# A three-stage kernel: the logit table stored row by row, an expert's side work moved to other places, and a new order behind the last attention tile

## The chip, the cores and the metric

The kernel runs on one core of a Trainium2 chip, and the metric is the device time in microseconds, start to end of one execution. The core has five engines that run their own instruction streams and wait for each other by semaphores: TensorE (PE in the rows; its weight loads are PEld), VectorE (DVE), ScalarE (ACT), GpSimd (POOL) and SyncE (SP, which here only issues transfers). Sixteen DMA engines move data between DRAM and on-chip memory.

## The reference, cut to what matters

Three stages run one after the other on 3072 tokens of width 384 (4 batches, 768 positions, 8 heads of 48). The core of it:

```python
# 1 linear attention, per batch and head
y[t] = r[t] @ (state + (u*k[t]) outer v[t]);  state = w*state + k[t] outer v[t]
# 2 top-1 mixture of 8 experts, only for tokens with x @ w_skip > 0
e = argmax(x @ w_gate);  g = softmax(x @ w_gate)[e]
x[tok] = x[tok] + g * (relu(x[tok] @ w1[e]) @ w2[e])
# 3 soft mixture, 32 slots (4 for each of 8 experts)
logits = x @ phi                              # 3072 x 32
d = softmax(logits, over tokens);  slot_in = d.T @ x
slot_out[e] = relu(slot_in[e] @ w1[e]) @ w2[e]
c = softmax(logits, over slots);   out = c @ slot_out
```

## The kernel before, in words

All work is on one core, written engine by engine in the order in which it is to run; there is no scheduler. A wait stands in the engine's stream, and everything behind it on that engine waits too.

**Attention.** 24 tiles of 128 tokens (NT = 24). Each tile's transposes, products and state update interleave with those of its neighbours. Behind it in the same loop run the gate logits of earlier tiles, two tiles as a pair (`gate_pair`, `pair_T`, `copy_pair`, `copy_pair_back`), and for groups of 6, 6, 4, 4, 4 tiles the routing: `choose` (maximum), `one_hot`, `ranks` (PE: place of each token within its expert), `weigh`, `place` (row number `pos`), `mask`. The offsets in the loop say how many tiles later each step of a group runs. GpSimd then scatters each token's row (384 values and its logits) to the DRAM table `routed_rows` at `pos`. Group 3 (tiles 16 to 19) is finished, and group 4 (tiles 20 to 23) handled whole, behind the loop; tiles 22 and 23 have their gates by the function `gates`, one tile at a time.

**The stretch to the experts.** When all rows are scattered, SyncE loads them back by expert (`xg`). Meanwhile the slot logits of the tokens that go to no expert (`Lm`) are transposed on PE (L1448) for their maximum, with eight warm-up matmuls ahead of and eight behind the product that spreads this maximum (L1261, L1454); their slot sums over all 24 tiles are L1460. Then `rows_T(0)` (L1407) and expert 0.

**Experts.** For each of 8 experts, on 224 rows: the up product (L1525, 8 column blocks `f` x 3 `kk` x 3 partial products = 72 matmuls, shown as x27 and x45 where other work is put between), `rows_T` of the next expert, and the down product (L1565, 72 matmuls). After block `f == 2` stands `y_back` of the expert before (L1469, L1475): back-transpose and slot logits of its rows, which GpSimd then scatters to the DRAM table `slot_logits`. In experts 5, 6 and 7 one more item of side work stands after block `f == 5`: `logits_T(0)` (L1495), `exp_T(0)` (L1503) and `slot_sum(0)` (L1511) for the first four experts' rows, with waits ahead of them.

**Behind the last expert.** Expert 7's `y_back`, the maximum and the sums of the second four experts, then the sum over the four partial blocks (L1583), its division by the denominator (L1208 to L1210), its transposition (L1586) and the copy `slT` (L1212).

**Soft mixture.** Eight soft experts run with `up` (L1600), `hidden_T` (L1611) and `down` (L1621), whose weights are loaded as matrices 0 to 15 (`load_soft`, L442), each 1.5 MB. Weight 2e is for `up(e)`, 2e+1 for `down(e)`. Between them come the combine weights: ScalarE issues a load of the whole table `slot_logits` back to chip after its first `hs` copy (L863), VectorE subtracts the row maximum (L1231, L1232), ScalarE takes the exponential (L866), and PE transposes six groups (`quad_T`, L1632). Then the output product (L1654) and the stores.

## Time and profile before

| what | value |
|---|---|
| three runs | 425.04, 426.23, 426.35 us, median 426.23 |
| the profiled execution's own time | 425.4 us |
| its span in the trace | 423.7 us |
| PE busy | 363.5 us, 86% |
| DVE, ACT, POOL busy | 233.2, 161.2, 116.1 us |
| moved by DMA | 79.61 MB, mean 188 GB/s |

The span is what the hardware profiler recorded; the 1.7 us between it and the execution's own time lie outside the instructions. PE looks nearly full, but this is a mean over stages. The 40-slice strip of the page shows where it isn't (a slice is 10.6 us, a digit is tenths):

```profile
PE   5899999999999966899999999979799969019970
PEclk9999999999999995999999999989989967757986
DMA  7798999896364002899858655444435599930038
```

Three places stand out: slices 14 to 16 (about 148 to 180 us), slices 26, 28 and 32 (within and at the end of the expert stage), and slices 34 and 35 (about 360 to 381 us), where PE does next to nothing.

### The profile page before, as it was taken

Reading aid. Unit: us, or ns where it says so; the run is one execution under the profiler, and the core shown is the slowest. Engines: PE = TensorE matmul, PEld = TensorE weight load, DVE = VectorE, ACT = ScalarE, POOL = GpSimd, SP = SyncE. Lnnn points to the kernel's source line nnn. Section 1 sums busy time; section 2 is a strip of 40 time slices with the busy share of each in tenths; the row PEclk is TensorE's granted clock in tenths of the full one; section 3 lists DMA queues with packets and bytes.
Section 4 is the critical chain, followed back from the end, with each engine's and each line's share of the span. In section 5 each row is a group of like instructions: output and inputs, shape, how many; then the busy total and the mean of one; then the engine's idle time right before and its main releaser. Section 6 shows DMA issues by size and latency. Waiting matters only on the chain.

```text
span 423.7 us, 9451 instructions
## 1 busy us (share of the span) xinstructions
PE 363.5 (86%) x3885; PEld 315.5 (74%) x3885; DVE 233.2 (55%) x523; ACT 161.2 (38%) x331; POOL 116.1 (27%) x139
## 2 busy tenths in 40 slices
PE   5899999999999966899999999979799969019970
PEld 5788888888888856599999999969798924004450
DVE  6666677678686854575755657554646140041261
ACT  1344355345346530364544565434243110013250
POOL 2875446587297515000101101010101010000000
PEclk9999999999999995999999999989989967757986
DMA  7798999896364002899858655444435599930038
GB/s 142 166 249 226 276 236 230 180 239 131 67 146 97 30 22 74 243 292 380 301 171 323 228 175 158 149 152 150 152 121 172 166 375 384 354 107 2 2 138 310
DMA packets 115132, 79.61 MB, mean 188 GB/s; under 512 B 84638, under 2 KB 108463, under 8 KB 115088
## 3 DMA queue, kind: packets, MB, share of 16 engines
q1 hardware_dynamic: 106288, 72.62, 58.4%
q10 hardware_dynamic: 6752, 3.67, 3.2%
q0 software_dynamic: 2048, 2.70, 1.8%
q8 instruction: 32, 0.52, 0.5%
q14 instruction: 12, 0.10, 0.1%
HBM read 68.15 MB, written 13.51 MB: 193 GB/s over the span
## 4 chain that ended last, share of the span: by engine, by line
PE 77%; DVE 8%; DMA 7%; issue 3%; ACT 2%; DVEq 0%; POOL 0%; SPq 0%; POOLq 0%; ACTq 0%
PE bank L1565 16%; PE bank L1525 14%; PE bank L1348 6%; DMA bT_area<-slot_logits 6%; PE bank L1373 5%; PE bank L1379 5%; PE bank L1282 3%; PE bank L1368 3%; PE bank L1621 3%; PE bank L1273 2%; PE bank L1292 2%; PE bank L1313 2%; PE bank L1475 2%; PE bank L1600 2%; PE bank L1302 2%
## 5 line engine op out<-in xcount | busy, mean ns | idle before, releaser
L645 POOL DMA_INDIRECT slot_logits<-Lg,idu x16 | 15.3, 955 | 158.9 <-DVE Lg L1131 156.4
L1525 PE MATMUL bank<-xgTp_low,w1p_high 128*128 128x224 f32 x192 | 53.5, 279 | 1.6 <-DVE xgTp_low L1110 1.6
L1565 PE MATMUL bank<-hTp_high,w2p_low 128*128 128x224 f32 x192 | 54.7, 285 | 0.0
L1565 PE MATMUL bank<-hTp_low,w2p_high 128*128 128x224 f32 x192 | 54.0, 281 | 0.0
L1565 PE MATMUL bank<-hTp_high,w2p_high 128*128 128x224 f32 x192 | 53.9, 281 | 0.0
L1525 PE MATMUL bank<-xgTp_high,w1p_low 128*128 128x224 f32 x192 | 52.7, 274 | 0.0
L1525 PE MATMUL bank<-xgTp_high,w1p_high 128*128 128x224 f32 x192 | 52.6, 274 | 0.0
L1110 DVE TENSOR_TENSOR w2p_low<-w2s,w2p_high 128x1536 fp32r<-128x1536 f32 x16 | 28.1, 1754 | 36.7 <-ACT w2p_high L708 36.7
L1029 DVE TENSOR_TENSOR am<-bank,upper 128x512 f32<-128x512 f32 x48 | 30.9, 685 | 27.7 <-PE bank L1348 27.5
L1525 PEld LDWEIGHTS bank<-xgTp_low,w1p_high 128*128 128x128 f32 x192 | 36.9, 192 | 2.4 <-DVE xgTp_low L1110 1.8
L1565 PEld LDWEIGHTS bank<-hTp_high,w2p_low 128*128 128x128 f32 x192 | 38.4, 200 | 0.0
L1565 PEld LDWEIGHTS bank<-hTp_low,w2p_high 128*128 128x128 f32 x192 | 38.2, 199 | 0.0
L1565 PEld LDWEIGHTS bank<-hTp_high,w2p_high 128*128 128x128 f32 x192 | 38.2, 199 | 0.0
L1525 PEld LDWEIGHTS bank<-xgTp_high,w1p_high 128*128 128x128 f32 x192 | 36.9, 192 | 0.0
L1525 PEld LDWEIGHTS bank<-xgTp_high,w1p_low 128*128 128x128 f32 x192 | 36.9, 192 | 0.0
L831 ACT ACTIVATE hTp_high<-bank 128x448 fp32r<-128x448 f32 x32 | 17.4, 544 | 45.1 <-PE bank L1525 45.0
L596 POOL TENSOR_TENSOR kt<-kin,wk 128x384 f32<-128x384 f32 x24 | 24.2, 1008 | 33.1 <-DMA kin<-in_k_dram 20.3
L599 POOL DMA_INDIRECT routed_rows<-xt,pos x24 | 23.9, 997 | 29.7 <-DVE pos L1011 24.7
L1163 DVE SCALAR_TENSOR_TENSOR hTp_low<-bank,hTp_high 128x448 fp32r<-128x448 f32 x32 | 19.8, 619 | 21.3 <-ACT hTp_high L831 21.2
L1110 DVE TENSOR_TENSOR w1p_low<-w1s,w1p_high 128x1024 fp32r<-128x1024 f32 x24 | 28.0, 1220 | 1.8 <-ACT w1p_high L708 1.8
L1348 PE MATMUL bank<-aT,bT_area 64*128 64x128 f32 x384 | 27.9, 285 | 0.8 <-ACT bT_area L665 0.8
L1373 PE MATMUL bank<-am,vin 128*64 128x128 f32 x384 | 25.6, 275 | 1.9 <-DVE am L1029 1.9
(225 smaller groups left out, 745.1 us busy)
## 6 DMA issues: line engine op xcount, KB each, us to landing
w1s<-in_moe_w_dram SPq DMA_DIRECT2D x8, 1536.0 KB, 6.6
w2s<-in_moe_w_dram SPq DMA_DIRECT2D x8, 1536.0 KB, 7.0
home<-in_moe_w_dram SPq DMA_DIRECT2D x6, 1536.0 KB, 13.1
rin<-in_r_dram SPq DMA_DIRECT2D x24, 192.0 KB, 3.7
kin<-in_k_dram SPq DMA_DIRECT2D x24, 192.0 KB, 4.8
vin<-in_v_dram SPq DMA_DIRECT2D x24, 192.0 KB, 3.8
out_dram<-home SPq DMA_DIRECT2D x12, 384.0 KB, 4.7
w1s<-in_moe_w_dram SPq DMA_DIRECT2D x6, 512.0 KB, 5.3
```

The source lines that it names most:

```text
L596: g.tensor_tensor(kt[s][:, :, 0:D], kin[s][:, :, :], wk[:, :, 0:D], ALU.mult).then_inc(kt_ready, 1)
L599: g.indirect_dma_start(out=xs_d, out_offset=bass.IndirectOffsetOnAxis(ap=pos[:, t:t + 1], axis=0), in_=xt[:, t, :], in_offset=None, bounds ...
L645: g.indirect_dma_start(out=l_d, out_offset=bass.IndirectOffsetOnAxis(ap=idu[e % 2][j][0:n, :], axis=0), in_=Lg[0:n, j, e, :], in_offset=No ...
L831: nc.scalar.activation(hTp[HI][:, 2 * q:2 * q + 2, :], bank[2 + q][:, 0:2 * T1].rearrange("p (k t) -> p k t", t=T1), ACT.Relu).then_inc(h_ ...
L1029: V.tensor_tensor(am[:, j::2, :], p_A[j][:, :].rearrange("p (h c) -> p h c", c=C), upper[:, :].unsqueeze(1).to_broadcast([P, NP, C]), ALU. ...
L1110: return V.tensor_tensor(out, x, hi.bitcast(fp32), ALU.subtract)
L1163: V.scalar_tensor_tensor(hTp[LO][:, 2 * q:2 * q + 2, :], bank[2 + q][:, 0:2 * T1].rearrange("p (k t) -> p k t", t=T1), 0.0, hTp[HI][:, 2 * ...
L1348: last = T.matmul(p_A[h % 2][:, n * C:(n + 1) * C], bT[t % 2][half(h % 2), n, :], aT[t % 2][half(h % 2), n, :], start=True, stop=True, til ...
L1373: last = T.matmul(p_yT[half(h % 2), h // 2 * C:(h // 2 + 1) * C], vin[t % 3][:, h, :], am[:, h, :], start=(h < 2), stop=(c == 0 and h >= H ...
L1379: last = T.matmul(p_yT[i:i + D, h // 2 * C:(h // 2 + 1) * C], st[c % 2][half(h % 2), h // 2, :], aT[t % 2][half(h % 2), h // 2, :], start= ...
L1525: last = T.matmul(bank[2 + f // 2][:, (f % 2) * T1:(f % 2 + 1) * T1], w1p[part_w][:, kk, f * P:(f + 1) * P], xgTp[part_x][:, kk, :], start ...
L1565: last = T.matmul(out_y, w2p[part_w][:, f, kk * P:(kk + 1) * P], hTp[part_h][:, f, :], start=(f == 0 and i == 0), stop=(f == NF - 1 and i ...
```

## The change

It has six parts.

1. **Logit table.** `l_tiles` reads the DRAM table as "(p t)" where it was "(t p)": token row p x 24 + t holds tile t of partition p, so one partition's 24 x 32 logits are one run of 3072 bytes, where they were 24 runs of 128 bytes. The row number of each token (`iota "tok"`) follows. ScalarE issues the load back ahead of its first `hs` copy, where it was behind it; the subtraction, the exponential and the six transpositions (`quad_T`) each go one soft expert later.
2. **First group's maximum and slot sums.** In experts 5, 6 and 7 `logits_T(0)`, `exp_T(0)` and `slot_sum(0)` stand behind all eight up blocks, where they stood behind block `f == 5`, and without the waits ahead of them. `logits_T(0)` and `exp_T(0)` write bank 7, where it was bank 0; what they produce is now waited for ahead of the last third of the down product.
3. **Behind the last attention tile.** Pairs of tiles 20, 21 and 22, 23 both go through `gate_pair` behind the loop (`gates` is gone), with four `xT` and two `gT` buffers; `one_hot(3)` moves into tile 23's turn ahead of the diagonal term; `place(3)` stands ahead of `add_own(23)`; groups 3 and 4 read their ranks straight from PSUM, with no copy by ScalarE; `ranks` multiplies the running totals first and the `upper` product last and waits for less; `mask` goes from 6 to 7 tiles behind its group; what `place` did for rows that don't fit is its own piece `spill`.
4. **Warm-ups.** The two blocks of eight warm-up matmuls around L1454 become three each.
5. **Expert 7.** Two thirds of its back-transposes and slot logits move into its own down product, ahead of block `f == 5` of the last third; the rest of the transposes follows the slot logits; the rows are added in two column pieces.
6. **Slot sums.** The sum over four blocks comes out of PE already transposed, by three matmuls with `fold`; the division by the denominator moves to the soft mixture's result (`osb`), and the denominator is worked out beside soft expert 0.

SyncE's wait for `S0_mm` also goes behind the loads of expert 2's weights.

The core of the diff, with "..." for what is left out:

```diff
-    WARM_ROWS = 32
+    WARM_SHORT = 3
...
-            xT = [overlay(early, f"xT{i}", [P, KD, P]) for i in range(2)]
-            gT = overlay(early, "gT", [P, P])
+            xT = [overlay(early, f"xT{i}", [P, KD, P]) for i in range(4)]
+            gT = [overlay(early, f"gT{i}", [P, P]) for i in range(2)]
...
-        PAIRS = NT // 2 - 1
+        PAIRS = NT // 2
+        LAST = PAIRS - 1
...
-        l_tiles = l_d.rearrange("(t p) s -> p t s", p=P)
+        l_tiles = l_d.rearrange("(p t) s -> p t s", t=NT)
...
-            return (bank[0], bank[4])[g][:, 0:T1]
+            return (bank[7][:, 2 * P:2 * P + T1], bank[4][:, 0:T1])[g]
 
         def p_dB(g, j):
-            return (bank[0], bank[5])[g][0:(P, T1B)[j], j * P:(j + 1) * P]
+            at = (2 + j, j)[g] * P
+            return (bank[7], bank[5])[g][0:(P, T1B)[j], at:at + P]
...
-            sp.wait_ge(S0_mm, 1)
 
             for n in range(RAW, E):
                 sp.wait_ge(w1_lo, KD * (n - RAW + 1))
                 load_weights(sp, n, 0)
                 sp.wait_ge(w2_lo, W2Q * (n - RAW + 1))
                 load_weights(sp, n, 1)
+                if n == RAW:
+                    sp.wait_ge(S0_mm, 1)
...
-            iota("tok", 0, [[C, NT]], 1)
+            iota("tok", 0, [[1, NT]], NT)
...
-            copy_pair_back(PAIRS - 1)
-            copy_ranks(IN_LOOP)
             copy_xT(NT - 2)
-            copy_gates(NT - 2)
             copy_xT(NT - 1)
-            copy_gates(NT - 1)
+            copy_pair(LAST - 1)
+            copy_pair(LAST)
+            copy_pair_back(LAST - 1)
+            copy_pair_back(LAST)
             exp_gates(IN_LOOP + 1)
-            copy_ranks(IN_LOOP + 1)
...
+            for i in range(2):
+                act.wait_ge(l_scat[i], 32 * (E // 2))
+            act.dma_start(cc, l_tiles).then_inc(lt_in, 16)
...
-                if e == 0:
-                    for i in range(2):
-                        act.wait_ge(l_scat[i], 32 * (E // 2))
-                    act.dma_start(cc, l_tiles).then_inc(lt_in, 16)
-                if e == 1:
+                if e == 2:
                     act.wait_ge(csub_ready, 1)
                     nc.scalar.activation(cc, cc, ACT.Exp).then_inc(c_ready, 1)
                     act.wait_ge(c_ready, 1)
                     for g in range(2):
                         quad_high(g)
-                if e >= 2:
-                    g = e - 2
-                    act.wait_ge(cT_mm, g + 1)
-                    nc.scalar.activation(parts_c[:, 4 * g:4 * g + 4, :], bank[g % 2][:, :].rearrange("p (t q) -> p t q", q=P),
-                                         ACT.Copy).then_inc(cT_ready, 1)
-                    if g + 2 < G4:
-                        quad_high(g + 2)
+                if e >= 3:
+                    copy_cT(e - 3)
+                    if e - 1 < G4:
+                        quad_high(e - 1)
+            copy_cT(G4 - 1)
...
-                dve.wait_ge(rk_ready, q + 1)
-                link(V.tensor_tensor(g_pr[:, 0:n, :], g_rk[:, 0:n, :], oh_own[:, 0:n, :], ALU.mult))
+                if q < IN_LOOP:
+                    dve.wait_ge(rk_ready, q + 1)
+                    link(V.tensor_tensor(g_pr[:, 0:n, :], g_rk[:, 0:n, :], oh_own[:, 0:n, :], ALU.mult))
+                else:
+                    dve.wait_ge(rank_mm, q + 1)
+                    link(V.tensor_tensor(g_pr[:, 0:n, :], grouped(p_rank(q)), oh[:, 0:n, :], ALU.mult))
...
+                if t == NT - 1:
+                    one_hot(IN_LOOP)
...
-                for piece, after in ((choose, 2), (one_hot, 3), (weigh, 4), (place, 5), (mask, 6)):
-                    if group_of(t, after) is not None:
-                        piece(group_of(t, after))
+                for piece, step in ((choose, 2), (one_hot, 3), (weigh, 4), (place, 5), (spill, 5), (mask, 7)):
+                    q = group_of(t, step)
+                    if q is not None and (q < IN_LOOP or piece is choose):
+                        piece(q)
             weigh(IN_LOOP)
+            place(IN_LOOP)
             add_own(NT - 1)
-            place(IN_LOOP)
+            spill(IN_LOOP)
             mask(IN_LOOP)
             choose(IN_LOOP + 1)
             one_hot(IN_LOOP + 1)
             weigh(IN_LOOP + 1)
             place(IN_LOOP + 1)
+            spill(IN_LOOP + 1)
...
+            dve.wait_ge(y7_mm, 1)
+            for j in range(2):
+                add_cols(E - 1, j, 0, 2 * P, bank[j][0:(P, T1B)[j], 0:2 * P])
             slot_logits(E - 1)
             row_max(1, "B")
             dve.wait_ge(mg_ready, 2)
             V.tensor_tensor(M["0B"][:, :], M["0A"][:, :], M["B"][:, :], ALU.max).then_inc(m0_ready, 1)
-            add_rows(E - 1, 0)
-            add_rows(E - 1, 1)
+            dve.wait_ge(yb_mm, E)
+            for j in range(2):
+                add_cols(E - 1, j, 2 * P, DM, p_third(j)).then_inc(y2_ready, 1)
...
-            dve.wait_ge(sfold_mm, 1)
-            link(V.tensor_scalar_add(den[:, :], bank[1][0:NSL, DM:DM + 1], EPS))
-            link(V.reciprocal(srec[:, :], den[:, :]))
-            V.tensor_scalar(sn, bank[1][0:NSL, 0:DM], srec[:, 0:1], None, ALU.mult).then_inc(sn_ready, 1)
             dve.wait_ge(slT_mm, 1)
...
+                    dve.wait_ge(den_mm, 1)
+                    link(V.tensor_scalar_add(den[:, :], bank[0][:, 0:1], EPS))
+                    link(V.reciprocal(srec[:, :], den[:, :]))
+                if e == 1:
...
-            V.tensor_copy(osb, bank[7][:, 0:DM]).then_inc(osb_ready, 1)
+            V.tensor_scalar(osb, bank[7][:, 0:DM], srec[:, 0:1], None, ALU.mult).then_inc(osb_ready, 1)
...
+                if q >= 1:
+                    pe.wait_ge(cum_ready, q)
+                else:
+                    pe.wait_ge(oh_ready, 1)
+                T.matmul(p_rank(q), ones[:, :], tot[q % 2][:, :].unsqueeze(1).to_broadcast([P, n, E]), start=True, stop=False)
                 pe.wait_ge(oh_ready, q + 1)
-                pe.wait_ge(cum_ready, q + 1)
-                T.matmul(p_rank(q), upper[:, :], oh[:, 0:n, :].rearrange("p c e -> p (c e)"), start=True, stop=False)
                 for j in range(n - 1):
                     T.matmul(p_rank(q)[:, (j + 1) * E:], ones[:, :], oh[:, j, :].unsqueeze(1).to_broadcast([P, n - 1 - j, E]),
                              start=False, stop=False)
-                T.matmul(p_rank(q), ones[:, :], tot[q % 2][:, :].unsqueeze(1).to_broadcast([P, n, E]), start=False,
+                T.matmul(p_rank(q), upper[:, :], oh[:, 0:n, :].rearrange("p c e -> p (c e)"), start=False,
                          stop=True).then_inc(rank_mm, 1)
...
-            pair_T(PAIRS - 1)
             ranks(IN_LOOP)
+            back(NT - 1)
             x_T(NT - 2)
-            back(NT - 1)
-            gates(NT - 2)
             x_T(NT - 1)
-            pe.wait_ge(lg_ready, 2 * (PAIRS + 1))
-            gates(NT - 1)
+            gate_pair(LAST - 1)
+            gate_pair(LAST)
+            pair_T(LAST - 1)
+            pair_T(LAST)
             ranks(IN_LOOP + 1)
+            pe.wait_ge(cum_ready, len(GROUPS))
...
-            warm_up(WARM, bank[5])
+            warm_up(WARM_SHORT, bank[5])
...
-                    if f == 5 and e in (MAX_AT, BACK_AT, SUM_AT):
-                        pe.wait_ge(y2_ready, 2 * e)
-                        if e == MAX_AT:
-                            logits_T(0)
-                        elif e == BACK_AT:
-                            pe.wait_ge(lr_ready, 2 * e)
-                            exp_T(0)
-                        else:
-                            pe.wait_ge(yc_ready, 2 * e)
-                            slot_sum(0, bank[7]).then_inc(SA_mm, 1)
+                if e == MAX_AT:
+                    logits_T(0)
+                elif e == BACK_AT:
+                    exp_T(0)
+                elif e == SUM_AT:
+                    slot_sum(0, bank[7]).then_inc(SA_mm, 1)
...
-                    if e == MAX_AT:
-                        pe.wait_ge(dT_ready, 1)
-                    if e == BACK_AT:
-                        pe.wait_ge(dB_ready, 1)
...
-                    if e == SUM_AT and kk == KD - 1:
-                        pe.wait_ge(SA_ready, 1)
+                    if kk == KD - 1:
+                        if e == MAX_AT:
+                            pe.wait_ge(dT_ready, 1)
+                        elif e == BACK_AT:
+                            pe.wait_ge(dB_ready, 1)
+                        elif e == SUM_AT:
+                            pe.wait_ge(SA_ready, 1)
...
+                        if e == E - 1 and kk == KD - 1 and f == 4:
+
+                            pe.wait_ge(yc_ready, 2 * e + 1)
+                            pe.wait_ge(y2_ready, 2 * e)
+                            pe.wait_ge(h_lo, 4 * E)
+                            back_T((0, 1)).then_inc(y7_mm, 1)
+                            slot_L(e, (0, 1))
...
-            pe.wait_ge(y2_ready, 2 * (E - 1))
-            pe.wait_ge(h_lo, 4 * E)
-            y_back(E - 1)
+            pe.wait_ge(yc_ready, 2 * E)
+            slot_L(E - 1, (2,)).then_inc(l_mm, 1)
+            back_T((2,), last_third=True).then_inc(yb_mm, 1)
...
-            T.matmul(bank[1][0:NSL, 0:DM + 1], fold[:, 0:NSL], ssb[:, :], start=True, stop=True).then_inc(sfold_mm, 1)
-            pe.wait_ge(sn_ready, 1)
             for kk in range(KD):
-                last = T.transpose(bank[5][:, kk * NSL:(kk + 1) * NSL], sn[:, kk * P:(kk + 1) * P], ident[0:NSL, 0:NSL])
+                last = T.matmul(bank[1][:, kk * NSL:(kk + 1) * NSL], ssb[:, kk * P:(kk + 1) * P], fold[:, 0:NSL],
+                                start=True, stop=True)
             last.then_inc(slT_mm, 1)
+            T.matmul(bank[0][:, 0:1], fold[:, :], ssb[:, DM:DM + 1], start=True, stop=True).then_inc(den_mm, 1)
...
-                if e >= 2:
-                    quad_T(e - 2)
+                if e >= 3:
+                    quad_T(e - 3)
                 if e >= 1:
                     down(e - 1)
+            quad_T(G4 - 1)
```

On PE behind the last attention tile, before (xt and yT are the transposes of rows and attention outputs, wg the gate weights, tot the running totals, oh the one-hot rows of a group, gT the pair's gates):

```order
L1336 MATMUL bank<-tot,ones 128x32
L1302 MATMUL bank<-ident,xt 128x128 x3
L1292 MATMUL bank<-ident,yT 128x128 x4
L1324 MATMUL bank<-wg,xT 128x41 x3
L1302 MATMUL bank<-ident,xt 128x128 x3
L1324 MATMUL bank<-wg,xT 128x41 x3
L1332 MATMUL bank<-oh,upper 128x32
L1334 MATMUL bank<-oh,ones 128x24
L1334 MATMUL bank<-oh,ones 128x16
L1334 MATMUL bank<-oh,ones 128x8
L1336 MATMUL bank<-tot,ones 128x32
L1398 MATMUL bank<-tot,ones 128x8
```

and after, from the end of tile 23 on:

```order
L1356 MATMUL bank<-tot,ones 128x32
L1359 MATMUL bank<-oh,ones 128x24
L1359 MATMUL bank<-oh,ones 128x16
L1359 MATMUL bank<-oh,ones 128x8
L1361 MATMUL bank<-oh,upper 128x32
L1319 MATMUL bank<-ident,yT 128x128 x4
L1330 MATMUL bank<-ident,xt 128x128 x6
L1341 MATMUL bank<-xT,wg 64x128 x12
L1347 MATMUL bank<-ident,gT 128x128 x2
L1356 MATMUL bank<-tot,ones 128x32
L1359 MATMUL bank<-oh,ones 128x24
L1359 MATMUL bank<-oh,ones 128x16
```

The ranks of group 3 now start with the totals, both last pairs are multiplied in one go and turned back behind that, and the two `128x41` products are gone.

On PE in expert 5, before (bank 4 and 5 hold column blocks 4 to 7 of the up product, Lg the slot logits of the first four experts):

```order
L1525 MATMUL bank4<-xgTp_low,w1p_high 128x224
L1525 MATMUL bank4<-xgTp_high,w1p_low 128x224
L1525 MATMUL bank4<-xgTp_high,w1p_high 128x224
L1495 MATMUL bank0<-ident,Lg 128x128
L1495 MATMUL bank0<-ident,Lg 128x96
L1525 MATMUL bank5<-xgTp_low,w1p_high 128x224
L1525 MATMUL bank5<-xgTp_high,w1p_low 128x224
L1525 MATMUL bank5<-xgTp_high,w1p_high 128x224
```

and after:

```order
L1545 MATMUL bank5<-xgTp_low,w1p_high 128x224
L1545 MATMUL bank5<-xgTp_high,w1p_low 128x224
L1545 MATMUL bank5<-xgTp_high,w1p_high 128x224
L1515 MATMUL bank7<-ident,Lg 128x128
L1515 MATMUL bank7<-ident,Lg 128x96
L1433 MATMUL bank0<-ident,xg 128x128
L1433 MATMUL bank0<-ident,xg 128x96
```

The two transposes of Lg left the place between block 5 and block 6, go to bank 7, and stand ahead of expert 6's row transposes (xg).

On ScalarE at the start of the soft mixture, before (bT_area holds the logit table read back, hid_home the copies `hs`):

```order
L818 ACTIVATE mexp<-mdif 128x2
L847 ACTIVATE S0s<-S0s,mexp 128x385
L859 ACTIVATE hid_home<-bank 128x256
L863 DMA bT_area<-slot_logits 128x24x32
L859 ACTIVATE hid_home<-bank 128x256
L866 ACTIVATE bT_area<-bT_area 128x768
L850 ACTIVATE bT_area<-bT_area 128x4x64 x2
L859 ACTIVATE hid_home<-bank 128x256
```

and after:

```order
L824 ACTIVATE mexp<-mdif 128x2
L853 ACTIVATE S0s<-S0s,mexp 128x385
L857 DMA bT_area<-slot_logits 128x768
L874 ACTIVATE hid_home<-bank 128x256 x3
L877 ACTIVATE bT_area<-bT_area 128x768
L860 ACTIVATE bT_area<-bT_area 128x4x64 x2
L874 ACTIVATE hid_home<-bank 128x256
```

The load stands ahead of the first `hs` copy and has 768 elements in a run, where it had 32, and three `hs` copies stand ahead of the exponential (L877, before L866), where there were two.

## Rows read from the trace of the kernel before

**Rows 1.** Waits: engine, line waited for: us in total, times, longest.

```profile
DVE rmx L1231 <- DMA bT_area<-slot_logits: 20.1, 1, 20.1
```

**Rows 2.** Chain in order of time, soft mixture: start, us, what.

```profile
349.83 2.83 PE bank L1600 x24
...
352.74 23.33 DMA bT_area<-slot_logits
...
390.94 1.43 PE bank L1621 x16
...
394.46 1.43 PE bank L1621 x16
...
400.23 2.76 PE bank L1621 x32
```

**Rows 3.** Transfers issued in 341.4:342, 354:359.2, 359.25:362; last column us to landing.

```profile
slot_logits<-Lg,idu POOLq DMA_INDIRECT x1, 6.0
...
home<-in_moe_w_dram SPq DMA_DIRECT2D x1, 1536.0 KB, 12.1
...
home<-in_moe_w_dram SPq DMA_DIRECT2D x1, 1536.0 KB, 16.6
```

**Rows 4.** Chain in order of time, expert stage and behind it.

```profile
251.25 3.02 PE bank L1525 x27
...
269.77 3.02 PE bank L1525 x27
...
293.65 3.02 PE bank L1525 x27
...
329.31 8.04 PE bank L1565 x72
...
342.86 2.77 PE bank L1511 x16
```

**Rows 5.** Timeline behind the last expert: start, us, engine, line, out<-in.

```profile
337.63 1.26 PE L1475 MATMUL bank<-wg,yTs 128*128 128x32 f32 x12
...
339.51 0.41 PE L1495 MATMUL bank<-ident,Lg 128*128 128x128 f32 x2 [0.37 <-DVE Lg L1131]
...
346.40 1.49 PE L1583 MATMUL bank<-ssb,fold 128*32 128x385 f32 x2 [0.81 <-DVE ssb L1206]
...
348.95 0.52 PE L1586 MATMUL bank<-ident,low_home 32*128 32x32 f32 x3 [1.07 <-DVE low_home L1210]
...
349.51 0.26 DVE L1212 COPY slT<-bank 128x96 f32<-128x96 f32 x1 [0.62 <-PE bank L1586]
```

**Rows 6.** Chain in order of time, end of attention to expert 0.

```profile
151.23 0.83 PE bank L1313 x12
...
166.43 3.41 PE bank L1261 x16
...
170.27 2.12 PE bank L1261 x16
...
172.39 4.02 PE bank L1460 x48
...
178.74 8.30 PE bank L1525 x72
```

**Rows 7.** Timeline, same stretch: last choose, last place, first load of rows.

```profile
157.85 0.20 DVE L970 TENSOR_REDUCE bank<-lgs 128x4 f32<-128x32 f32 x1 [1.07 <-ACT xt L700]
...
162.52 0.16 DVE L1011 TENSOR_TENSOR pos<-g_row,bank 128x4 uint32<-128x4 f32 x1
...
170.04 0.34 SPq L498 DMA_DIRECT2D xg<-routed_rows  x1
```

**Rows 8.** Stretches: PE, PEld, DVE, ACT, POOL busy (x), PEclk, DMA share, GB/s.

```profile
160.80:170.80 10.00, 6.95 (x33) 6.85 (x34) 3.63 (x18) 0.20 (x1) 4.77 (x5) 0.50 0.19 68
172.40:176.40 4.00, 4.00 (x49) 1.44 (x50) 2.33 (x3) 0.00 (x0) 0.00 (x0) 1.00 0.98 251
...
342.90:345.60 2.70, 2.69 (x16) 0.49 (x16) 0.22 (x2) 0.82 (x2) 0.00 (x0) 0.50 1.04 389
```

109 lines of the change are left out of this document (54 added, 55 removed).

## The prediction

> **What bounds the kernel now.** I read the page first: PE is busy for 86% of the span and follows the chain for most of it, so I looked for the places where it is not. The waits are next [rows 1]: VectorE waits 20.1 us in one piece for the logit table. The chain shows who hangs on it [rows 2]: the load of `slot_logits` is issued at 352.74 and lands 23.33 later; the soft experts from the third on, the output product and the stores follow it. So from the start of the soft mixture (349.83) to the end of the last `down` (400.23 + 2.76 = 402.99) 53.2 us pass, though a soft expert costs PE only 394.46 - 390.94 = 3.52 us once the wait is over.
>
> Second, what else could hold that place: the weights. The last one is issued at about 359.3 and lands 16.6 later, at 375.9, the one before it is issued by 359.2 and lands 12.1 later, by 371.3 [rows 3]. They are hidden behind the table's load now, and come next when it goes.
>
> Third, the expert stage [rows 4]. A round without side work takes 269.77 - 251.25 = 18.52 us, the next one 293.65 - 269.77 = 23.88. From 269.77 to the last down product's end (329.31 + 8.04 = 337.35) three rounds take 67.6 us, where three plain ones would take 55.6.
>
> Fourth, the small steps behind expert 7 [rows 5], and the stretch from the last attention tile to expert 0 [rows 6, 7], with the granted clock of the stretches beside them [rows 8].
>
> **The change, part by part.** All times here are of the profiled execution: span 423.7, own time 425.4, near the low side of the three runs (median 426.2).
>
> *Table and soft mixture.* The load moves the same 384 KB in 128 runs of 3072 bytes for 3072 runs of 128. No row of before shows such a load beside saturated weight traffic. From below: the 384 KB at the stretch's 389 GB/s [rows 8] are 1.0 us. From above: the old 23.3 us, if it is the queue ahead of it that counts and not the runs. I take 6 us, nearer the low end, since the number of runs falls 24 times; the bytes are too few to matter. It is issued when GpSimd's last scatter has landed, about 341.5 + 6.0 = 347.5 [rows 3], so it lands about 353.5. VectorE asks for it after its second `hm`, about 355: nothing waits. ScalarE and PE get the exponential and the transposes one expert later, where the three ops of about 1 us each lie beside PE's products.
>
> Then PE sets the pace. Two `up` at the half clock, 2.83 each [rows 2], 5.7; the next `up` and `down` of soft experts 0 to 2, two rounds without the table's transposes, about 2.9 each, with 1.5 us for the clock that is still half and the first transpose: 13.0 in all. Four rounds of 3.52: 14.1. The last round: 2.76 for two `down`, and transposes for 1.5: 4.2. Sum 31.3.
>
> Against this stand the weights. Count from the same end of expert 7: `slT` is ready at 345.9 (below), so weight 14 is wanted at 345.9 + 13.0 + 3 x 3.52 = 369.5 and weight 15 at about 375.8. They land by 371.3 and at 375.9 now [rows 3], and some 1 to 2 us sooner without 3072 small pieces between them and with earlier issues. I add 0.7 us for this. 53.2 - 32.0 = **21.2 us gained**. Bounds: 5 (the load stays long) to 23.
>
> *Experts 5 to 7.* The three rounds become 3 x 18.52 = 55.6, plus their side work, which stays: two pairs of transposes at 0.41 each [rows 5], 0.8; the slot sums, 2.77 at half clock [rows 4, 8], so about 1.4; and what now lies inside expert 7's down product, four transposes and 8 of the 12 pieces of L1475 (1.26 for 12 with a wait inside), 1.2. Together 59.0. 67.6 - 59.0 = **8.6 gained**. The results are wanted only ahead of the last third of the down product, some 5 us later, which covers VectorE's maximum and ScalarE's exponential. What is late next is VectorE: its scaling of S0 in round 5 now stands ahead of the next expert's low parts, about 2 us in a cover of 8.04. If that cover fails it costs up to those 2 us. Bounds: 3 to 9.5.
>
> *Behind expert 7.* From 337.35 to the end of L1212 (349.51 + 0.26) are 12.4 us. The slot logits follow the last copy at once: 0.8 sooner. The row additions shrink from 1.1 to 0.5 ahead of the maximum's row: 0.6. The fold, the division and the transposes take 349.51 - 346.40 = 3.1; three matmuls of 32 columns replace them, for which L1586 is the nearest row, 0.52 for three, with 0.1 for the denominator: 2.5 gained. Together **3.9**, between 2.5 and 4.5. The scaling moves to `osb`, which is copied anyway.
>
> *Attention's end.* Tile 22's mask leaves the way of its diagonal term (three ops near 0.2 each: 0.5). The ops of this paragraph that stand in no row take 0.15 to 0.6 us each. Behind tile 23 the two single gate products with a copy between each become two pairs (0.83 each [rows 6]) back to back; their row adds a copy, a transpose back and a copy, and I get 0.7 us. From the last `choose` to its `place`, 162.52 - 157.85 = 4.7 us [rows 7], go ScalarE's copy with its hop (0.3), the totals' product (0.5) and the wait for the totals (0.5): 1.3. Both groups' rows then leave earlier, the last by 2.5, and the loads at 170.04 come at about 167.5 and land ahead of PE's need. The warm-ups: 3.41 us become 1.28 at the same rate, 2.1 gained, as the maximum is ready by then; of the second 2.12 only 0.7, since VectorE and ScalarE need the rest. Together 5.4.
>
> What these warm-ups kept up is lost: the clock. It was 0.50 in 160.8 to 170.8 and 1.00 in the sums L1460, 4.02 us [rows 8, 6]. At 0.50 the same kind of matmul took 2.77 / 16 = 173 ns against 84 here, so L1460 could take 8.3: 0 to 4.3 more. PE starts sooner but works less densely; I take 1.0. **4.4 gained**, between 0 and 6.
>
> The Trainium skill, "TensorE: Matmul & The Clock Gate", Part 1, says that the throttled clock is the default and that only sustained activity releases it, which speaks against cutting warm-ups. The trace agrees in so far as the clock was at 1.2 GHz until after L1448 and the first block. By the rule the clock would rise later relative to L1460, which is the first rival below.
>
> *SyncE's wait* behind expert 2's loads brings these forward by less than 1 us beside row loads that aren't waited for: 0.
>
> **Sum.** 21.2 + 8.6 + 3.9 + 4.4 = 38.1. 425.4 - 38.1 = 387.3; halfway to the runs' median, I say 387.5.
>
> **The rivals.**
>
> *The clock stays half through L1460* and into expert 0: all of the 4.3 instead of 1.0, and some of expert 0. For it: 10 us at 0.50 just before. Against it: PE is busy almost without gaps from L1448. 391.5.
>
> *The expert rounds keep their stalls*, only at another place: PE waits ahead of the last third for `dT`, `dB` or the sums, because ScalarE and VectorE come late. For it: their streams have the same work. Against: the stalls lie where PE had waited for row additions of the same round. About 7 of the 8.6 lost: 394.5.
>
> *The readback is as long as before*, because it waits behind the weights' backlog. For it: DMA is at more than 1.0 in the stretch. Then it lands at 347.5 + 23.3 = 370.8, and behind it come what came behind 376.07 before (26.9 us) less one expert, some 22: the end of `down` goes from 377.9 to 392.8. 402. Against it: the old load landed only with the last weight, 0.2 us behind it, though issued before it, so it was served a piece at a time; 24 times fewer pieces need 24 times fewer turns.
>
> The Trainium skill, "DMA: Bandwidth & Descriptors", Queues, rings and completion order, says that an engine drains a whole packet of one queue before it turns to the next. By that rule eight runs on each engine would wait for a few packets of weights, a short wait and no 23 us.
>
> *Slower than before.* If with fewer warm-ups the clock doesn't come back, the 144 matmuls of a round, 2 x 8.04 us, take twice that. It needs 38.1 / 16.1, or 2.4 rounds at half clock, to eat the gain; at three rounds the time is 436. Against it: every dense up product in the trace ran at the full rate, and expert rounds have no warm-ups.
>
> **Chances.** Forecast 0.71 (its own range 382 to 391); clock at L1460 0.08; stalls kept 0.08; long readback 0.07; slower 0.01; 0.05 for better than 382. The range 382 to 397 holds the first three. A measurement of this kernel can tell 0.3% from no change; faster by more 0.98, within it 0.01, slower 0.01.
>
> **What would show it.** Right: VectorE's wait for the table under 1 us, and the load's landing within 8 us; no wait of PE for `hid_home` above 2 us; rounds 5 and 6 under 19.5 us; L1460's successor starts at about 171 to 173, expert 0 at 174 to 175; `slT` 8 to 9 us behind the last down product. A PE wait for weights (`home`) ahead of `up(7)` of more than 2 us would show that the bound is the weights' traffic, sooner than I say. Wrong would be a longer L1460 at 0.50, a gap ahead of the last third of rounds 5 to 7, or an `hs` copy that waits for the scatters ahead of the load on ScalarE.

## The result and the profile after

The changed kernel takes 386.38 us (median of four runs, 385.20 to 388.64) against 425.79 us (425.04 to 426.35) for the kernel before on the same chip: a ratio of 0.908, with a 95% interval of 0.903 to 0.913. The forecast was 387.5 us with a range of 382 to 397. The profiled execution took 385.44 us with a span of 383.7; before it was 425.4 and 423.7.

The strips of the page after, 40 equal slices of the span (PE's busy share in tenths, the granted TensorE clock in tenths, the DMA engines' share in tenths):

```profile
PE   5899999999999998589999999999999998999860
PEclk9999999999999999789999999999999999599986
DMA  7799999989645600159988685454554474999258
```

PE is now busy for 352.5 us, 92% of the span. Counted from 0, as in the strips of before, one slice near half clock is left between expert 0 and the stores (slice 34, 326 to 336 us, behind expert 7), and slices 16 and 17, at the attention's end, stand at 0.7 and 0.8.

The chain that ended last, from expert 5 on (start, duration, what). It answers to [rows 4, 5] and [rows 2]:

```profile
263.97 3.02 PE bank L1545 x27
282.69 3.02 PE bank L1545 x27
301.43 3.02 PE bank L1545 x27
...
321.12 1.09 PE bank L1582 x9
...
326.73 2.77 PE bank L1531 x16
...
330.26 1.49 PE bank L1608 x6
...
332.13 4.58 PE bank L1624 x48
...
340.36 14.81 DMA home<-in_moe_w_dram
...
355.22 1.50 PE bank L1624 x24
...
361.78 1.47 PE bank L1645 x16
```

Rounds 5 and 6 are 282.69 - 263.97 = 18.72 and 301.43 - 282.69 = 18.74 us long; they were 23.88 and 23.32. The last down product ends at 321.12 + 1.09 = 322.21. The soft mixture's down products end at 361.78 + 1.47 = 363.25, where [rows 2] had 402.99. In between the chain passes through a weight's load (weight 14), no longer through the table's.

Three rows of the timeline after show the end of the fold, the table and that weight (start, busy time, engine, line, operation; in brackets the idle time before and what ended it):

```profile
331.79 0.26 DVE L1235 COPY slT<-bank 128x96 f32<-128x96 f32 x1 [1.58 <-PE bank L1608]
...
339.36 0.95 DVE L1258 TENSOR_REDUCE rmx<-bT_area 128x24 f32<-128x768 f32 x1
...
355.22 1.50 PE L1624 MATMUL bank<-home,slT 128*32 128x256 f32 x24 [1.25 <-DMA home<-in_moe_w_dram]
```

The maximum `rmx` has no idle time ahead of it, where [rows 1] had 20.1 us. PE's wait for weight 14 is 1.25 us, although the chain, which follows a load back to its issue, puts 14.81 us there. The table's load itself, from the view of DMA issues (KB, us from issue to landing), against 23.3 us in [rows 3]:

```profile
bT_area<-slot_logits ACTq DMA_DIRECT2D x1, 384.0 KB, 7.6
```

And the attention's end in the chain after, against [rows 6]:

```profile
161.81 1.54 PE bank L1474 x6
163.35 1.28 PE bank L1288 x6
...
166.52 4.09 PE bank L1486 x48
...
172.93 8.30 PE bank L1545 x72
```

Expert 0 starts at 172.93, where it started at 178.74.

**Where the 40.0 us of span went**, each piece between two marks that both traces have:

| piece | before | after | gain | forecast |
|---|---|---|---|---|
| start to expert 0 | 178.74 | 172.93 | 5.8 | 4.4 |
| experts 0 to 4 | 91.03 | 91.04 | 0.0 | 0 |
| experts 5 to 7 | 67.58 | 58.24 | 9.3 | 8.6 |
| behind expert 7, to the end of the `slT` copy | 12.4 | 9.84 | 2.6 | 3.9 |
| soft mixture, to the last `down` | 53.2 | 31.2 | 22.0 | 21.2 |
| tail | 20.71 | 20.45 | 0.3 | 0 |
| sum | | | 40.0 | 38.1 |

### The profile page after: what moved, and what is told of

Read it like the earlier page. It is cut to its first block, busy times and chain, and to the rows that moved or that the text cites. A ratio compares the mean times of both kernels' runs of the same rounds, so it can differ in the third digit from the quotient of the medians.

```text
span 383.7 us, 9416 instructions
## 1 busy us (share of the span) xinstructions
PE 352.5 (92%) x3869; PEld 307.7 (80%) x3869; DVE 233.1 (61%) x524; ACT 160.9 (42%) x328; POOL 116.1 (30%) x139
## 4 chain that ended last, share of the span: by engine, by line
PE 82%; DVE 7%; DMA 5%; issue 2%; ACT 1%; DVEq 0%; POOL 0%; SPq 0%; POOLq 0%; ACTq 0%
PE bank L1545 17%; PE bank L1582 17%; PE bank L1373 7%; PE bank L1398 5%; PE bank L1404 5%; DMA home<-in_moe_w_dram 4%; PE bank L1309 3%; PE bank L1393 3%; PE bank L1300 3%; PE bank L1319 3%; PE bank L1341 2%; PE bank L1500 2%; PE bank L1330 2%; PE bank L1624 2%; DVE home L1277 2%
## 5 line engine op out<-in xcount | busy, mean ns | idle before, releaser
L1582 PE MATMUL bank<-hTp_high,w2p_low 128*128 128x224 f32 x192 | 53.3, 278 | 0.0
L1582 PE MATMUL bank<-hTp_low,w2p_high 128*128 128x224 f32 x192 | 52.7, 275 | 0.0
L1582 PE MATMUL bank<-hTp_high,w2p_high 128*128 128x224 f32 x192 | 52.5, 274 | 0.0
L1582 PEld LDWEIGHTS bank<-hTp_high,w2p_low 128*128 128x128 f32 x192 | 36.8, 192 | 0.6 <-issue 0.6
L1582 PEld LDWEIGHTS bank<-hTp_high,w2p_high 128*128 128x128 f32 x192 | 36.9, 192 | 0.0
L1582 PEld LDWEIGHTS bank<-hTp_low,w2p_high 128*128 128x128 f32 x192 | 36.9, 192 | 0.0
L1373 PEld LDWEIGHTS bank<-aT,bT_area 64*128 64x128 f32 x384 | 23.3, 187 | 4.7 <-issue 4.6
```

The lines of the kernel that those rows point to most:

```text
L1373: last = T.matmul(p_A[h % 2][:, n * C:(n + 1) * C], bT[t % 2][half(h % 2), n, :], aT[t % 2][half(h % 2), n, :], start=True, stop=True, til ...
L1582: last = T.matmul(out_y, w2p[part_w][:, f, kk * P:(kk + 1) * P], hTp[part_h][:, f, :], start=(f == 0 and i == 0), stop=(f == NF - 1 and i ...
```

## The experiments

Medians are given with the ratio to the kernel before, its interval in brackets; times of single steps are those of each profiled execution. Each changed kernel ran four or six times, and its times spread over 1.5 to 3.7 us.

### The table: runs of bytes, or the time of its issue

*Only the layout of the table is added to the kernel before; the load is still issued behind the first `hs` copy.*

```diff
-        l_tiles = l_d.rearrange("(t p) s -> p t s", p=P)
+        l_tiles = l_d.rearrange("(p t) s -> p t s", t=NT)
-            iota("tok", 0, [[C, NT]], 1)
+            iota("tok", 0, [[1, NT]], NT)
```

> The kernel before with one part of the change: the logit table stored and read with 3072 bytes in a run, the load still issued behind the first hs copy. Theory A (the 23.3 us of the load are its 3072 runs of 128 bytes): it lands 6 to 9 us after its issue at about 352.7, the soft mixture is then paced by PE and by weights 14 and 15 (which land by about 371 and 375), the time falls by 16 to 20 us, to 406 to 410. Theory B (the load waits for the weights queued ahead of it, whatever its runs): it still lands 20 us or more after its issue and the time falls by less than 4 us, to 422 or more.

Measured: 409.07 us, 0.959 (0.955 to 0.963). The chain:

```profile
353.69 8.02 DMA bT_area<-slot_logits
```

The load is issued as late as before (353.69; before 352.74) and takes 8.0 us for 23.3. The soft mixture ends at 387.78, 15.2 sooner. Theory A, the runs, holds.

It isn't the whole of the 22.0 us, though. From the first `up` to the last `down` the mixture takes 53.2 us before, 37.0 here and 31.1 in the kernel after. Here PE still waits 4.6 us for an `hs` copy that stands on ScalarE behind the exponential, and 0.4 more for the table; in the kernel after both waits are gone. This points to the earlier issue and to the use of the table one soft expert later. The issue is tested below; the later use has no run of its own.

*The same two lines undone in the kernel after; the load stays early.*

> The changed kernel with one part undone: the table again in runs of 128 bytes, everything else (earlier issue, later use) as changed. Theory A (runs): the load, issued at about 331.8, takes about 23 us again, VectorE waits for it from 339.4 to about 355, PE behind it; the soft mixture becomes 13 to 17 us longer, 399 to 403. Theory B (backlog, or the earlier issue is what helped): under 4 us longer, 390 or less.

Measured: 403.86 us, 0.948 (0.945 to 0.950), 0.9 above the expected range. The chain and, below it, the DMA packets of one stretch of 5 us (queue, packets, MB, share of the 16 engines; q1 carries the weights, q10 the table):

```profile
333.36 26.39 DMA bT_area<-slot_logits
```

```profile
q1 hardware_dynamic: 872, 1.62, 94.6%
q10 hardware_dynamic: 872, 0.11, 15.2%
```

```profile
DMA  9092290094990402999090909429999904229999
DMA  9092290094990402999090909429999904229999
```

Each of the two holds 32 packets of either queue. So the 16 engines repeat one order every 0.16 us, with two packets of each queue per engine, and a queue's turn is one or two packets long here. A packet of the table moves 128 bytes, one of the weights about 1.9 KB on average (1.62 MB / 872). The table needs 3088 / 16 = 193 packets on each engine, at 5 x 16 / 872 = 0.09 to 5 x 16 / 696 = 0.12 us for a pair of one table packet and one weight packet: 18 to 22 us, and its packets run from about 337 to 359. It fills only 10 to 15% of the engines' time. With runs of 3072 bytes there are 9 packets on each engine, and it is done within 3 to 4 us of the first packet:

```profile
q1 hardware_dynamic: 74, 0.14, 36.0%
q10 hardware_dynamic: 77, 0.24, 59.6%
```

(kernel after, 336 to 337 us, again nearly equal counts). This is what the prediction had argued, "served a piece at a time", now seen in the counts. The Trainium skill, "DMA: Bandwidth & Descriptors", Queues, rings and completion order, lets an engine take turns between queues a packet at a time, and gives a typical packet about 9 to 17 descriptors. The alternation agrees with the trace (872 to 872). A turn of 9 runs or more doesn't for this table: 32 and 32 runs in 0.16 us on 16 engines leave room for one or two.

*The layout stays, and only the issue goes back behind the first `hs` copy.*

```diff
-            for i in range(2):
-                act.wait_ge(l_scat[i], 32 * (E // 2))
-            act.dma_start(cc, l_tiles).then_inc(lt_in, 16)
...
                 nc.scalar.activation(hs[e % 2], bank[2 + e % 2][:, 0:F // 4], ACT.Relu).then_inc(hs_ready, 1)
+                if e == 0:
+                    for i in range(2):
+                        act.wait_ge(l_scat[i], 32 * (E // 2))
+                    act.dma_start(cc, l_tiles).then_inc(lt_in, 16)
```

> The changed kernel with the load of the table issued behind the first hs copy again, 3 us later. Theory A (the runs made the gain, the place of the issue is nearly free): the load lands at about 342.6, VectorE waits some 3 us for it, but most of this is hidden ahead of the wait for weight 14: 0 to 1.5 us longer, 386 to 388. Theory C (the place of the issue matters, since ScalarE's and VectorE's streams hang on it for the rest of the mixture): 3 us or more longer, 389.4 or more.

Measured: 386.97 us, 0.908 (0.905 to 0.911), which can't be told from the kernel after. The load, issued at 336.04, lands 6.94 later; the soft mixture takes 31.5 for 31.1, counted from the first `up`. Theory A again: between these two profiled executions the early issue is worth 0.4 us.

### The attention's end alone

*Part 3 is put alone into the kernel before, with the warm-ups of eight left as they are; of its diff, shown with the change, two places.*

```diff
+            place(IN_LOOP)
             add_own(NT - 1)
-            place(IN_LOOP)
...
-            gates(NT - 2)
             x_T(NT - 1)
-            pe.wait_ge(lg_ready, 2 * (PAIRS + 1))
-            gates(NT - 1)
+            gate_pair(LAST - 1)
+            gate_pair(LAST)
```

> The kernel before with one part of the change: the new order of gates, ranks and places behind the last attention tile (and mask one tile later); warm-ups, experts and the table as before. Theory D (the path through the gates and ranks to the logits' transpose sets expert 0's start): L1448's counterpart starts 3.1 us sooner, expert 0 too, the time falls by 2.5 to 3.5 us, to 422.3 to 423.3. Theory E (without the shorter warm-ups the row loads or the warm-ups themselves take it back): less than 1 us.

Measured: 420.94 us, 0.986 (0.981 to 0.990). In the profile the transposes of the slot logits `Lm` (L1463 here, L1448 before) start at 161.64 for 164.89, and expert 0 at 175.09 for 178.74:

```profile
161.64 1.54 PE bank L1463 x6
...
175.09 4.95 PE bank L1540 x42
```

3.65 us from the new order: the path is the one of Theory D, though the gain is over its 3.1. The median fell by 5.1 us (426.04 for the kernel before in the same set), more than the 2.5 to 3.5 expected. What is left of the kernel after's 5.8, 2.2 us, goes to the shorter warm-ups; eight against three give 2.0 below, between two single executions.

### The expert rounds: the place of the side work, or its bank

*The side work of experts 5 to 7 goes back to block 5 with its waits and to bank 0.*

```diff
+                    if f == 5 and e in (MAX_AT, BACK_AT, SUM_AT):
+                        pe.wait_ge(y2_ready, 2 * e)
...
-            return (bank[7][:, 2 * P:2 * P + T1], bank[4][:, 0:T1])[g]
+            return (bank[0], bank[4])[g][:, 0:T1]
```

> The changed kernel with the side work of experts 5, 6 and 7 undone: behind block 5, in bank 0, with the old waits. Theory F (these waits made PE idle in the rounds): rounds 5 and 6 take 23 to 24 us again for 18.7 in the changed kernel, and the time is 8.5 to 10 us longer, 395 to 396.5. Theory G (the gain came from elsewhere and would show in other rounds, or the slack behind expert 7 takes it up): under 4 us longer.

Measured: 397.97 us, 0.935 (0.930 to 0.940), 1.5 above the expected range. PE's waits in the rounds (what waited, for what, us in total, times, longest), and the chain through round 5:

```profile
PE bank L1514 <- DVE xg L1158: 0.8, 1, 0.8
PE bank L1432 <- ACT dT L819: 2.3, 1, 2.3
PE bank L1432 <- DVE dB L1174: 1.8, 1, 1.8
```

```profile
273.95 1.06 DVE xg L1158 x2
...
279.26 0.46 ACT dT L819
...
279.85 0.90 PE bank L1432 x6
280.75 9.56 PE bank L1584 x72
```

The round is 23.88 us long, as before. PE waits 0.8 for the row additions (`xg`) and 2.3 for `dT`, 3.1 in all. Then the down product takes 9.56 where it takes 8.06: the granted clock is 0.53 from 280.75 to 284.00, right behind a stretch of 2.75 us in which PE was busy for 0.90. So 1.5 us of the stall's 5.2 are clock, not wait; most of the last 0.6 is in the transposes beside the waits (0.90 for 0.59 in L1432, 0.41 for 0.2 in L1514). The kernel before has much the same, 9.37 and 9.69, in its rounds 5 and 6. Theory F holds: the rounds' gain belongs to part 2 as a whole. About 1.6 us of the profiled execution is something else: its first up product took 9.93 for 8.30, which the last section takes up.

*The side work stands in block 5 again, but in bank 7 and without the waits that bank 0 needs.*

```diff
+                    if f == 5 and e == MAX_AT:
+                        logits_T(0)
...
+                    if f == 5 and e == SUM_AT:
+                        pe.wait_ge(yc_ready, 2 * e)
+                        slot_sum(0, bank[7]).then_inc(SA_mm, 1)
```

> The changed kernel with the side work put back behind block 5, but in bank 7 and without the waits for the row additions (only the wait for the last copy of bank 7 ahead of the sums stays). Theory H (the waits that bank 0 forced were the cost, the place costs nothing): the same as the changed kernel within 0.5 us. Theory I (the place itself costs, since it delays blocks 6 and 7 and what VectorE and ScalarE make of them): 1 to 4 us longer, with gaps ahead of the row transposes.

Measured: 386.79 us, 0.909. Rounds 5 and 6 take 18.74 and 18.75, and from expert 0's start to the last down product's end 149.28 us pass, against 149.27 in a second set of runs of the kernel after. Theory H: the place is worth nothing. What cost 5 us a round was bank 0. It was in demand on both sides of the side work. The row additions of the same round read it, so the side work had to wait for them (0.8 us). The next expert's row transposes (`rows_T`) write it, so they had to wait until the side work's result had been worked up into `dT` or `dB` (2.3 and 1.8 us). In bank 7 that result is wanted only ahead of the last third of the down product. This run changes bank and waits together, and doesn't say what each of the two waits is worth alone.

### Warm-ups: eight, none, three

*`WARM_SHORT = 3` becomes `WARM_SHORT = 8`, the length of the kernel before.*

> The changed kernel with eight warm-up matmuls in each of the two blocks again. Theory J (the warm-ups stood on the path, the clock is the same without them): 2.3 to 3.3 us longer, about 389, L1486 again at a granted clock of 1.00. Theory K (they buy back clock): less than 1.5 us longer, because L1486 or expert 0 runs faster than in the changed kernel.

*`WARM_SHORT = 3` becomes `WARM_SHORT = 0`.*

> The changed kernel without warm-up matmuls around L1480. Theory J (path only, the clock rises by the transposes' and sums' own activity): 0.3 to 1.5 us shorter, as at most 0.8 us of warm-ups stood on the path. Theory K (the six are needed for the clock): L1486 is at 0.50 for part or all of its time, 4.1 us become 6 to 8, and the time is 1 to 4 us longer.

*The kernel after once more, with six runs.*

> The changed kernel again, beside the next three on the same chip: 385 to 388.

The chain at the sums L1486 and expert 0's start, first with eight, then with none:

```profile
168.35 4.02 PE bank L1486 x48
...
174.70 7.41 PE bank L1545 x64
```

```profile
166.33 5.57 PE bank L1486 x48
...
174.23 7.85 PE bank L1545 x68
```

| warm-ups | L1486 starts | it takes | expert 0 | median |
|---|---|---|---|---|
| 8 + 8 | 168.35 | 4.02 | 174.70 | 387.79 |
| 3 + 3 (second set) | 166.27 | 4.09 | 172.69 | 387.82 |
| 3 + 3 (all nine profiled executions of kernels with three) | 166.27 to 167.66 | 4.09 to 4.65 | 172.69 to 174.07 | |
| 0 | 166.33 | 5.57 | 174.23 | 386.80 |

Without warm-ups the clock is 0.50 from 162 to 166 us and 0.64 from 166.5 to 170.5, and the sums take 1.5 us more (the mechanism of Theory K). With eight, the clock is up in time, and the warm-up itself stands in the way for 2.0 beside the control. But eight and none have one profiled execution each, and the nine with three differ among themselves by 1.4 us at expert 0's start. In one of them (the side work in block 5, bank 7) the clock was 0.50 until 168.0 and the sums took 4.65. So three comes out best by between 0.2 and 2 us, which isn't more than a hint. The medians don't show it either: they lie within 1.0 us of each other and within the spread of the kernel after's own runs (384.85 to 388.16). In the medians the choice of warm-ups is worth less than can be measured here.

### What bounds the kernel now: weights, clock, table

*Swap: weights 13 to 15 go to other places, so that weight 14 waits for a place that is free sooner.*

```diff
+        def place_of(n):
+            return {13: 2, 14: 0, 15: 1}.get(n, n)
...
-            load_soft(sp, 13)
-            sp.wait_ge(O_mm, 1)
             load_soft(sp, 14)
             sp.wait_ge(H_mm, 2)
-            load_soft(sp, 15)
+            load_soft(sp, 13)
+            sp.wait_ge(O_mm, 1)
+            load_soft(sp, 15)
```

> The changed kernel with weights 13, 14 and 15 in another order: 14 (for up 7) goes first and into the first place that comes free, 13 next, 15 last. Theory L (up 7 waits only because its weight comes behind one that is needed later): the wait of 1.25 us ahead of up 7 goes, the time is 0.8 to 1.4 us shorter. Theory M (the stream of weights as a whole is the bound): the wait moves to the last down and nothing is gained, within 0.4 us.

Measured: 383.67 us (383.40 to 385.21), 0.905 (0.901 to 0.908). PE no longer waits for a weight in the soft mixture, whose end comes at 362.04 (363.03 in the control); the profiled execution is 1.3 us shorter than the control. Theory L: the wait for weight 14 was real and can be had back. The median lies 4.2 us below the control's 387.82, where 0.8 to 1.4 was expected. The control's own executions stand 3 us apart (two near 385, four near 388), so the 1.3 us of the profiles is the sounder figure.

*Fill: 13 matmuls nobody reads stand in PE's gaps behind expert 7.*

```diff
+            def fill(n):
+                for i in range(n):
+                    T.matmul(bank[5][:, 2 * P:3 * P], ones[:, :], upper[:, :], start=True, stop=True)
```

> The changed kernel with 13 filler matmuls in PE's gaps behind expert 7 (2, 2, 4 and 5), to keep the clock up through the slot sums, the fold and the first two up products, which ran at 0.50 to 0.59. Theory N (the clock falls because of the gaps and PE sets the pace): slot sums 2.8 down to 1.5, up 0 and up 1 4.6 down to about 3, slT sooner by 1 to 2 us; but up 7 then waits longer for weight 14, so the end comes at most 0.5 us sooner. Theory O (the weights follow, since their places come free sooner): the time is 2 us or more shorter. Theory P (the fillers don't hold the clock and stand in the way): 0.5 to 1.5 us longer.

Measured: 385.93 us, 0.910 (0.906 to 0.914). The chain:

```profile
326.59 1.50 PE bank L1531 x16
...
329.40 0.60 PE bank L1616 x6
...
330.34 2.80 PE bank L1632 x48
...
337.01 18.14 DMA home<-in_moe_w_dram
...
355.20 1.50 PE bank L1632 x24
```

The clock is 1.00 from 324 to 333.5 us, where it was 0.58. The slot sums take 1.50 for 2.77, the fold 0.60 for 1.49, the first two `up` 2.80 for 4.58, and `up` starts at 330.34 for 332.13. So PE is 3.6 us ahead when they end. Yet it meets weight 14 at 355.20, where the kernel after met it at 355.22. Theory N had the end right, but not the reason: PE's wait for that weight is not longer but shorter, 0.7 us for 1.25.

```profile
PE bank L1643 <- ACT hid_home L874: 2.1, 1, 2.1
PE bank L1632 <- DMA home<-in_moe_w_dram: 0.7, 1, 0.7
```

The lead was lost before. PE waits 2.1 us for the fourth `hs` copy, which stands on ScalarE behind the exponential; VectorE had waited 3.5 us for the table, which was issued no sooner than before, at 331.93, since the last scatter has to land first. Another 0.4 us go to the table's first transpose. Behind this wait the clock is 0.50 from 343.6 to 347.0, and the transposes and the `down` there take 1.12 and 2.43 us for 0.60 and 1.50. That makes 3.9 us, less the 0.6 by which the last wait is shorter. Weight 14 landed when it did before and would have held PE in any case.

*Fill and swap together.*

> Both together. Theory N and L: with weight 14 early enough PE keeps part of what the fillers gain, 1.5 to 3.5 us shorter than the changed kernel, the rest goes into a wait for weight 15. Theory M or P: no more than the reordering alone.

Measured: 384.25 us (382.81 to 385.40), 0.905 (0.902 to 0.909). The end of the last `down` is 360.85, 2.2 sooner than in the control (363.03), and the span 381.0, the shortest of all. The gain is within what was expected; the new bound isn't the weight 15 that had been expected but the table, as with the fillers alone:

```profile
331.83 7.34 DMA bT_area<-slot_logits
```

PE waits 2.2 us for an `hs` copy (`hid_home`, L877) that stands on ScalarE behind the exponential, which waits for the table. Here the wait isn't followed by a lower clock. Swap alone and both together can't be told apart in the medians (383.67 and 384.25, intervals overlapping); the profile favours the two together. Against the kernel after in its second set of runs (387.82, 0.912, 0.908 to 0.916) the interval of swap alone is just clear, and that of the two together just touches. So there is a version some 2 to 4 us shorter; in the profiled executions it is 2.3 us, of which the swap alone gives 1.3.

## Why the prediction was right, and where it was off

*Table and soft mixture, 22.0 for 21.2: the mechanism as told.* The load was priced at 6 us from bounds of 1.0 and 23.3 and took 7.6. It was hidden with a margin of nothing to spare: it landed just as VectorE asked. The last weights were priced at 0.7 us and cost 1.25, but the PE part was 30.0 for 31.3. The two misses cancel in part. The third rival, a readback as long as before, falls with the first two experiments: it was the number of runs, not the queue ahead of them. That the term came out whole also hangs on the table's later use, for the layout alone gave 16.2 of the 22.0.

*Experts 5 to 7, 9.3 for 8.6.* A round with its pair of transposes takes 0.2 more than a plain one, where 0.41 was added: the 0.41 had been read at a wait's end, where PE starts again. The side work inside expert 7 cost 20.78 - 18.52 = 2.3 for 2.6. The prediction took the stall whole, as the difference of two rounds, and was right to: read as waits alone (0.8 + 2.3 us) it would have missed the 1.5 us of clock in each.

*Behind expert 7, 2.6 for 3.9: the term of the fold was mis-sized.* "Three matmuls of 32 columns replace them, for which L1586 is the nearest row, 0.52 for three." They cost 1.49:

```profile
L1608 PE MATMUL bank<-fold,ssb 128*128 128x32 f32 x6 | 1.5, 405 | 0.8 <-DVE ssb L1233 0.8
```

The count is the larger part of the reason: these three matmuls stand as six entries, two for each, while the three transposes of L1586 are three. [Rows 5] held the x3 that showed it; a matmul of the same kind, L1583 of the kernel before, has x2 for one instruction. Each entry is also longer, 0.25 us for 0.17 at the same half clock. It works on 128 x 128, where the transposes had 32 rows, but no run shows whether that is the cause. The fold's stage gained 1.6 us, not 2.5. The slot logits gave 0.5 for 0.8, the row additions 0.45 for 0.6. The whole term stayed inside its bounds (2.5 to 4.5) by less than 0.1.

*Attention's end, 5.8 for 4.4.* The last `choose` starts 1.8 sooner (1.2 forecast). From there to `place` the 1.3 us came as worked out, 3.34 for 4.67:

```profile
156.09 0.19 DVE L979 TENSOR_REDUCE bank<-lgs 128x4 f32<-128x32 f32 x1 [2.36 <-ACT lgs L706]
...
159.43 0.16 DVE L1024 TENSOR_TENSOR pos<-g_row,bank 128x4 uint32<-128x4 f32 x1
```

The run with the new order alone splits the 5.8. The new order gave 3.65, where its items had been put at 2.5 (0.5, 0.7 and 1.3, summed up as 2.6). The warm-ups gave 2.2, where 2.8 was forecast (2.1 + 0.7). The 1.0 us that was set aside for a lower clock in L1460's successor wasn't needed in this execution: 4.09 us at clock 1.00. Three sizes were off here, and they partly cancel. The first rival, a clock that stays half, didn't happen there; without any warm-up it does in part (5.57), in three other executions with three warm-ups the sums took 4.33 to 4.65, and in two of these the clock fell a little later, as the last section shows.

*The rest.* The second rival (the stalls move to the last third) falls with the rounds at 18.7. The slower case needed 2.4 rounds at half clock, and there was none. The four terms erred by +1.4, +0.7, -1.3 and +0.8 us. With the tail's 0.3 the sum is 1.9 us short of the measured 40.0 (387.3 for 385.44 in the profiled execution), and it owes part of that nearness to the fold's error, which goes the other way. The forecast for the median, 387.5, came out 1.1 too high.

Of the signs that it named for being right, the table's, the rounds' and the `hid_home` ones were seen. Three were not: expert 0 started at 172.93 (174 to 175 named), `slT` was ready 9.8 us behind the last down product (8 to 9 named), and L1460's successor started at 166.52 (171 to 173 named). The last one had contradicted the prediction's own sum, since 172.39 - 5.4 is 167.0.

## What to carry to other kernels

When a small transfer is slow beside big ones, count its packets against theirs in the same stretch: if the queues get equal turns, its time is its number of runs times a pair of turns, and fewer, longer runs shorten it where an earlier issue doesn't. When a wait is removed, read the next product too, since a stall can also cost clock behind it, and ask what next holds the same place. Read that from the waits and not from the end of the chain: with the fillers the chain still ran through weight 14, but it was the table, and a lower clock behind the wait for it, that took back over 3 us of what a full clock had given. Price a new matmul by a row with the same kind of operation, and compare the count of entries with the count of instructions first.

## What the runs showed of the hardware that was not expected

**The clock can fall inside a dense product.** In two profiled executions (the side work back in bank 0, and the old layout in the kernel after) expert 0's up product took 9.93 us where it takes 8.30. In the second of them, the windows (us, busy us and instructions of each engine, granted clock, DMA share, GB/s):

```profile
172.50:174.50 2.00, 0.76 (x6) 0.76 (x7) 0.92 (x2) 2.00 (x4) 0.00 (x0) 1.00 1.05 286
174.50:178.00 3.50, 3.50 (x19) 3.50 (x18) 1.98 (x2) 1.04 (x3) 0.00 (x0) 0.52 1.07 296
178.00:180.00 2.00, 2.00 (x20) 2.00 (x19) 1.25 (x2) 1.43 (x2) 0.00 (x0) 0.99 1.16 222
```

PE was idle for 1.6 us ahead of the product, which started at 173.74 at the full 2.4 GHz. The clock fell to 1.2 GHz at about 174.6, inside the product, and came back at about 178, so the product took 1.6 us more than elsewhere. The kernel after has the same gap in front of the product (171.35 to 172.93) and kept 1.00 in its profiled execution, and so did the run with the side work in block 5 and bank 7, whose product started at 173.74 too. PE's instructions up to there are the same in all four kernels. So the first rival's price is paid in some executions of the same instructions and not in others. The Trainium skill, "TensorE: Matmul & The Clock Gate", Part 1, says that the number of slow matmuls at a kernel's start differs from run to run of one kernel. These traces show a difference of that kind in the middle of one, 8.30 and 9.93 us for the same 72 matmuls.

**One kernel's times lie 3 us apart.** The kernel after gave 384.85 and 385.16 us with a mean clock of 0.964 to 0.966, and 387.77 to 388.16 with 0.956, in six runs in a row, with nothing between them; its first four runs stood at 385.20, 385.44, 387.33 and 388.64. The 1.6 us above are half of it at most. In the late-issue run another fall, to 0.79 on average from 150 to 158 us, let the transposes of `Lm` start at 162.92, 1.1 us later than in the kernel after. Whether such falls make up the 3 us isn't known, as only profiled executions have a trace and none of this kernel's had one of the longer times. It stays open. It matters for reading the results: differences under about 1.5 us between two versions, as of the warm-ups, are told only by profiles here.
